# Expert 0's first up product and most of the ranking, placed among attention's last slots

## The diff under test

**The preview** runs one slot earlier in each of its parts: TensorE's last part (`preview_rows`) stands before slot (3, 7)'s first `weigh_v` instead of late in that slot, and VectorE's last part, which names the rows, before that slot's `finish`.

**The first up product** is written out as 8 steps of 3 matmuls (`up_first`): two steps end slot (4, 0), two stand behind slot (4, 1)'s `weigh_v`, one ends that slot, and three follow attention's last `logits`. The first tile's rows are turned in slot (4, 0), the second tile's behind the last step. The bodies `turn_first`, `x_high_first` and `x_low_first` are those of `turn_x`, `x_high` and `x_low`.

**The ranking** of tiles 0 to 17 (`rank`, in four parts, with `rank_count` on TensorE) stands on VectorE in the two shortened slots; `choose`, `count` and `number` then handle only the 6 late tiles with what is known of the 18, and VectorE writes all the one-hot rows, of which ScalarE wrote the first 8 tiles before (1021, 1028).

**The gate columns** come with one DMA into the ring `stage`, issued in the last batch ahead of its stores, and ScalarE spreads them in four quarters in slot (4, 0), one ahead of `x_high_first` and three behind it. The loads of expert 1's weights wait for these.

```diff
@@ -276,6 +276,7 @@
             for p in range(H // 2):
                 sp.wait_ge(s.x_stored[p], 16 * (B - 1))
             sp.sem_inc(s.attended, 1)
+            load_gate2(sp, t, s, w_gate2)
             for p in range(H // 2):
                 store(B - 1, p)
             for p in range(H // 2):
@@ -375,7 +376,15 @@
                     transpose_qk(b, pair, first, units[:1])
                 if has_f:
                     pe.wait_ge(s.pT_moved, 3 * H * b + 2 + 3 * f + 3)
+                    if last and h == 7:
+                        preview_rows(t, s, pe)
                     weigh_v(f % H, range(2, NQ)).then_inc(s.weighed, 1)
+                if not has_h and has_g:
+                    pe.wait_ge(s.xT_moved, 2 * NPR * B)
+                    turn_first(t, s, pe, 0)
+                    rank_count(t, s, pe)
+                if not has_h and not has_g:
+                    up_first(t, s, pe, range(2, 4))
                 if has_g:
                     transpose_p(b, g, 0)
@@ -395,10 +404,8 @@
                     pe.wait_ge(s.heads_done, H * b + g + 1)
                     pe.wait_ge(s.pT_moved, 3 * H * b + 2 + 3 * g + 1)
                     weigh_v(g % H, range(0, 2))
-                if last and h == 4:
+                if last and h == 3:
                     preview_count(t, s, pe)
-                if last and h == 7:
-                    preview_rows(t, s, pe)
@@ -412,9 +419,13 @@
                     transpose_p(b, g, 2)
                 if h % 2 == 1 and has_f:
                     transpose_x(b, h // 2 - 1, turned, 1)
+                if not has_h:
+                    up_first(t, s, pe, range(0, 2) if has_g else range(4, 5))
 
             run_slots(pe, slot)
             logits(B - 1, NPR - 1)
+            up_first(t, s, pe, range(5, 2 * KD))
+            turn_first(t, s, pe, 1)
@@ -482,8 +493,16 @@
                 if has_h and h > 0 and h % 2 == 1 and not first:
 
                     dve.wait_ge(s.x_stored[h // 2], 16 * b)
+                if not has_h and has_g:
+                    dve.wait_ge(s.biased, NS * B + 3)
+                    rank(t, s, dve, 0)
+                if last and h == 7:
+                    dve.wait_ge(s.weighed, H * b + f + 1)
+                    preview(t, s, dve, 7)
                 if has_f:
                     finish(b, f)
+                if not has_h and not has_g:
+                    rank(t, s, dve, 3)
                 if has_g:
                     move_pT(b, g, 0)
                 if first and h == 0:
@@ -494,29 +513,33 @@
                     bias(b, h, 3)
                 if has_g:
                     move_pT(b, g, 1)
+                if last and h == 4:
+                    preview(t, s, dve, 2)
                 if last and h == 5:
-                    preview(t, s, dve, 2)
+                    preview(t, s, dve, 4)
                 if last and h == 6:
-                    preview(t, s, dve, 4)
-                if last and h == 7:
                     preview(t, s, dve, 6)
+                if not has_h and has_g:
+                    x_low_first(t, s, dve)
+                    rank(t, s, dve, 1)
                 if h % 2 == 0 and has_f and not (h == 2 and first):
                     add_logits(b, h // 2 - 2)
                 if has_h:
                     bias(b, h, 4)
                     bias(b, h, 5)
-                if last and h == 4:
                 if last and h == 5:
-                    preview(t, s, dve, 3)
-                if last and h == 6:
                     preview(t, s, dve, 5)
+                if not has_h and has_g:
+                    rank(t, s, dve, 2)
                 if first and h < 2:
 
                     bias_tables(t, s, dve, (range(1, 5), range(5, H))[h])
@@ -567,6 +590,10 @@
                                    bias=t.nmax[:, h % 2, i:i + 1], scale=-1.0).then_inc(s.exped, 1)
                     if i in (1, 3):
                         move_qk(b, pair, units[i // 2:i // 2 + 1])
+                if not has_h and has_g:
+                    spread_gate2(act, t, s, range(0, 1))
+                    x_high_first(t, s, act)
+                    spread_gate2(act, t, s, range(1, 4))
                 if h % 2 == 1 and has_f:
                     move_x(b, h // 2 - 1)
@@ -837,17 +876,133 @@
+def rank(t, s, dve, part):
+
+    n = ET * E
+    lg, chosen = t.logits[:, 0:ET, :], t.onehot[:, 0:n]
+    by_tile = lambda k: t.r[k][:, 0:n].rearrange("p (i e) -> p i e", e=E)
+    by_expert = lambda k: t.r[k][:, 0:n].rearrange("p (e i) -> p e i", e=E)
+    each = lambda a: a.unsqueeze(2).to_broadcast([P, ET, E])
+    best, row = t.c[:, 0, 0:ET], t.c[:, 2, 0:ET]
+    if part == 0:
+        dve.reduce_max(best, lg, AX.X).then_inc(s.early_chain, 1)
+        dve.memset(t.PS[:, 2, n:n + 1], 0.0).then_inc(s.early_chain, 1)
+        dve.memset(t.r[2][:, 0:n], 1.0).then_inc(s.early_chain, 1)
+        dve.wait_ge(s.early_chain, 17)
+        dve.tensor_tensor(by_tile(1), lg, each(best), ALU.is_equal).then_inc(s.early_chain, 1)
+        dve.memset(by_expert(2)[:, :, 0:1], 0.0).then_inc(s.early_chain, 1)
+        dve.wait_ge(s.early_chain, 19)
+        dve.tensor_tensor(by_tile(1), by_tile(1), t.rank_e[:, :].unsqueeze(1).to_broadcast([P, ET, E]), ALU.mult)\
+           .then_inc(s.early_chain, 1)
+        dve.wait_ge(s.early_chain, 20)
+        dve.tensor_reduce(t.c[:, 1, 0:ET], by_tile(1), axis=AX.X, op=ALU.max).then_inc(s.early_chain, 1)
+        dve.wait_ge(s.early_chain, 21)
+        dve.tensor_tensor(chosen.rearrange("p (i e) -> p i e", e=E), by_tile(1), each(t.c[:, 1, 0:ET]),
+                          ALU.is_equal).then_inc(s.early_chosen, 1)
+    if part == 1:
+        dve.wait_ge(s.early_summed, 3)
...
+    if part == 2:
+        dve.wait_ge(s.early_chain, 24)
+        dve.reduce_sum(row, by_tile(1), AX.X).then_inc(s.early_chain, 1)
+        dve.tensor_reduce(t.r[3][:, 0:E], chosen.rearrange("p (i e) -> p e i", e=E), axis=AX.X, op=ALU.add)\
+           .then_inc(s.early_chain, 1)
+        dve.wait_ge(s.early_chain, 26)
+        dve.tensor_copy(t.ri[:, 0, 0:ET], row).then_inc(s.early_chain, 1)
+        dve.tensor_copy(t.known[:, :], t.r[3][:, 0:E]).then_inc(s.early_chain, 1)
+        dve.wait_ge(s.early_chain, 28)
...
+        dve.tensor_copy(row, t.ri[:, 0, 0:ET]).then_inc(s.early_chain, 1)
+        dve.memset(t.r[2][:, 0:(NT - ET + 1) * E], 1.0).then_inc(s.early_chain, 1)
+        dve.memset(t.tb[:, 0:1], 0.0).then_inc(s.early_chain, 1)
+        dve.memset(t.act[:, 1, 0:1], 0.0).then_inc(s.early_chain, 1)
+        dve.wait_ge(s.early_chain, 34)
+    if part == 3:
+        dve.memset(t.r[2][:, 0:(NT - ET + 1) * E].rearrange("p (e i) -> p e i", e=E)[:, :, 0:1], 0.0)\
+           .then_inc(s.early_chain, 1)
+        dve.tensor_tensor(t.ob[0][:, 0:ET, :], t.iota_row[:, :].unsqueeze(1).to_broadcast([P, ET, P]),
+                          row.unsqueeze(2).to_broadcast([P, ET, P]), ALU.is_equal).then_inc(s.early_placed, 1)
+        dve.wait_ge(s.early_chain, 35)
+
+
+def rank_count(t, s, pe):
+
+    n = ET * E
+    pe.wait_ge(s.early_chosen, 2)
+    pe.matmul(t.PS[:, 2, 0:n], t.tri[:, :], t.onehot[:, 0:n], start=True, stop=True)
+    pe.matmul(t.PS[:, 2, n + 1:2 * n + 1], t.ones[:, :], t.onehot[:, 0:n].rearrange("p (i e) -> p e i", e=E),
+              start=True, stop=True).then_inc(s.early_summed, 1)
+
+
+def turn_first(t, s, pe, i):
+
+    st = s.moe[0]
+    pe.wait_ge(st.x_loaded, 16 * i + 16)
+    if i:
+        pe.wait_ge(st.x_split, i)
+    for c in range(KD):
+        last = pe.transpose(t.PS[:, 5, c * P:(c + 1) * P], t.xin[:, c * P:(c + 1) * P], t.ident[:, :])
+    last.then_inc(st.x_turned, 1)
+
+
...
+def up_first(t, s, pe, steps):
+
+    st = s.moe[0]
+    pe.wait_ge(st.x_split, 1)
+    pe.wait_ge(st.w_lo, KD)
+    for k in steps:
+        f, c = k // KD, k % KD
+        w = c * F + f * 512
+        for n, (lhs, part) in enumerate(((t.xTh, 0), (t.xTh, WBUF), (t.xTl, 0))):
+            last = pe.matmul(t.PS[:, f, :], lhs[:, c, :], t.W[:, w + part:w + part + 512],
+                             start=c == 0 and n == 0, stop=c == KD - 1 and n == 2)
+        if c == KD - 1:
+            last.then_inc(st.up_done, 1)
+
+
+    old = ET if known else 0
+    new = nt - old
+    by_act = 0 if known else nt // 3
+    pieces = [(old, nt)] if known else [(by_act, by_act + (nt - by_act) // 2), (by_act + (nt - by_act) // 2, nt)]
...
@@ -1043,9 +1219,11 @@
     def table_rows(pe):
         pe.wait_ge(st.placed, 1)
         pe.wait_ge(st.numbered, 1)
-        for n, (i0, i1) in enumerate([(0, by_act)] + pieces):
+        for n, (i0, i1) in enumerate([(0, old if known else by_act)] + pieces):
             if n:
                 pe.wait_ge(st.placed, 1 + n)
+            elif known:
+                pe.wait_ge(s.early_placed, 4)
             else:
                 pe.wait_ge(st.placed_act, 1)
             for i in range(i0, i1):
...
-DQ = 3 * D // 4
+DQ = D // 4
 
 
 def load_gate2(sp, t, s, w_gate2):
 
-    sp.wait_ge(s.attended, 2)
```

(44 more changed lines are left out.)

145 lines of the change are left out of this document (103 added, 42 removed).

## The program it belongs to

```python
def reference(q, k, v, n_global, n_local, moe_w_gate, moe_w1, moe_w2, moe2_w_gate, ...):
    x = attention(q, k, v)          # q, k, v: (4 batches, 8 heads, 768, 64); causal local band + a few global keys
    x = x.transpose(0, 2, 1, 3).reshape(3072, 512)
    x = moe(x)                      # top-1 of 8 experts
    return moe2(x)                  # the same, with a bias per modality added to the gate's logits

def moe(x, w_gate, w1, w2):         # w1: (8, 512, 1024), w2: (8, 1024, 512)
    logits = x @ w_gate
    idx = argmax(logits)
    gate = softmax(logits)[idx]
    for e in range(8):
        out[idx == e] = gate * (relu(x[idx == e] @ w1[e]) @ w2[e])
```

## Where the time went without the edit

| | us |
|---|---|
| median of 3 runs (1022.69 to 1022.88) | 1022.71 |
| the profiled execution | 1022.77 |
| its span (first to last instruction) | 1021.1 |
| TensorE busy | 960.8 |
| VectorE busy | 606.5 |
| ScalarE busy | 391.2 |
| GpSimd busy | 194.1 |

### Its profile

The page is one execution under the profiler, slowest core; times in us unless marked ns, Lnnn a source line. Parts: engine busy times, 40 slices in busy tenths (PEclk is TensorE's granted clock), DMA queues, the critical chain, the costliest instruction groups (busy, mean ns, idle before and its releaser), DMA issues.

```text
span 1021.1 us, 18835 instructions
## 1 busy us (share of the span) xinstructions
PE 960.8 (94%) x5380; PEld 815.1 (80%) x5381; DVE 606.5 (59%) x1608; ACT 391.2 (38%) x722; POOL 194.1 (19%) x263
## 2 busy tenths in 40 slices
PE   5999999999799999999999999469999999999994
PEld 4999999998677888888888888357888888888883
DVE  5666566667478979888897978772422225222241
ACT  4555555554173524434333333132322224222230
POOL 2002820000013312121221211011211222111110
PEclk9999999999789999999999999769999999999997
DMA  9978975620333525433351515003311115111110
GB/s 164 182 151 200 274 151 98 134 61 16 92 116 119 204 91 185 145 132 123 123 205 42 205 41 206 21 22 125 123 41 41 41 41 205 44 41 41 41 41 10
DMA packets 138556, 110.73 MB, mean 108 GB/s; under 512 B 101855, under 2 KB 114191, under 8 KB 138384
## 3 DMA queue, kind: packets, MB, share of 16 engines
q1 hardware_dynamic: 125952, 74.46, 27.8%
q0 software_dynamic: 11072, 35.69, 10.4%
q10 hardware_dynamic: 1488, 0.04, 0.1%
HBM read 87.36 MB, written 23.33 MB: 108 GB/s over the span
## 4 chain that ended last, share of the span: by engine, by line
PE 69%; DVE 3%; issue 1%; ACT 0%; POOL 0%; DVEq 0%; POOLq 0%
PE PS L1270 30%; PE PS L1290 29%; PE PS L1278 4%; PE PS L1259 2%; PE PS L363 1%; PE PS L1059 0%; PE PS L327 0%; PE PS L1303 0%; DVE val L986 0%; DVE xT_low L1442 0%; DVE ob L954 0%; DVE pT L445 0%; ACT xT_high L1385 0%; PE PS L1307 0%; DVE products L1469 0%
## 5 line engine op out<-in xcount | busy, mean ns | idle before, releaser
L1270 PE MATMUL PS<-W,xT_high 128*128 (+1 forms) x880 | 280.1, 400 | 4.8 <-DVE xT_low L1442 3.9
L1290 PE MATMUL PS<-W,hT_high 128*128 (+1 forms) x848 | 270.9, 400 | 0.0
L1270 PEld LDWEIGHTS PS<-W,xT_high 128*128 128x128 f32 x880 | 163.7, 191 | 37.8 <-issue 3.9
L1290 PEld LDWEIGHTS PS<-W,hT_high 128*128 128x128 f32 x848 | 155.4, 188 | 33.9
L1270 PE MATMUL PS<-W,xT_low 128*128 (+1 forms) x440 | 173.6, 394 | 0.0
L1290 PE MATMUL PS<-W,hT_low 128*128 (+1 forms) x424 | 167.6, 395 | 0.0
L1396 ACT ACTIVATE hT_high<-PS 128x512 fp32r<-128x512 f32 x110 | 59.8, 596 | 273.6 <-PE PS L1278 252.1
L1469 DVE CUSTOM_DVE_ANT_0 products<-y,gate_columns 128x512 f32<-128x512 f32 x224 | 141.1, 687 | 0.1
L1391 ACT ACTIVATE h<-PS 128x512 f32<-128x512 f32 x110 | 65.5, 598 | 164.2 <-PE PS L1270 160.6
L566 ACT ACTIVATE pbuf<-biased_scores,nmax 128x256 f32<-128x256 f32 (+1 forms) x192 | 87.2, 488 | 107.2 <-DVE nmax L436 105.9
L1442 DVE TENSOR_TENSOR xT_low<-PS,xT_high 128x512 fp32r<-128x512 f32 x57 | 39.3, 690 | 145.3 <-ACT xT_high L1385 145.2
(11 more groups left out here) (242 smaller groups left out, 1107.5 us busy)
## 6 DMA issues: line engine op xcount, KB each, us to landing
stage<-in_moe_w_dram SPq DMA_DIRECT2D x80, 512.0 KB, 5.6
mixed<-y POOLq DMA_DIRECT2D x30, 256.0 KB, 2.3
q_rows<-in_q_dram SPq DMA_DIRECT2D x32, 192.0 KB, 3.9
k_rows<-in_k_dram SPq DMA_DIRECT2D x32, 192.0 KB, 4.1
v_rows<-in_v_dram SPq DMA_DIRECT2D x32, 192.0 KB
attended<-x_rows SPq DMA_DIRECT2D x16, 384.0 KB, 3.4
v_before<-in_v_dram SPq DMA_DIRECT2D x32, 150.0 KB
stage<-in_moe_w_dram POOLq DMA_DIRECT2D x8, 512.0 KB, 9.7
```

What stands on the lines that cost most here:

```text
L1270: last = pe.matmul(t.PS[:, f, :], lhs[:, c, :], t.W[:, bass.ds(w + part, 512)], start=c == 0 and n == 0, stop=c == KD - 1 and n == 2)
L1290: last = pe.matmul(t.PS[:, 2, :], lhs[:, c, :], t.W[:, bass.ds(off + (c * D + part), D)], start=c == 0 and n == 0, stop=c == KF - 1 and n ...
```

## On the chip

Change in run time: -0.75%.

The changed kernel takes 1014.79 us (median of 4 runs, 1014.51 to 1016.0); in the same comparison the kernel before took 1022.7. The ratio is 0.9925, with a 95% interval of 0.9908 to 0.9943. So it is faster, by 7.9 us or 0.8%. The forecast was a gain of 11.25 us and 1011.5. The time lies 3.3 us above the forecast and above the forecast's own range (1008.5 to 1014), but inside the stated range, which goes to 1017.5 because it takes in a rival. The profiled execution took 1014.87 us with a span of 1013.2.

What follows compares the result with a forecast made beforehand. TensorE, busy 94% of the span, bounds the kernel. Of 16.45 us lost where attention meets the first mixture, 5.2 remain; the 11.25 gain takes 1022.77 to 1011.5 us, own range 1008.5 to 1014, stated range 1008.5 to 1017.5.

Steps and rivals of the forecast that it cites:

- 16.45 us of waits and slow work: TensorE from 255.8 to 307.6: 8.6 us idle plus 7.85 lost at half clock, the most a reorder can win.
- The preview's term: TensorE's 1.2 us wait in `preview_rows` goes, with the preview one slot earlier; the rest put at zero.
- The up product: First mixture's up product fills TensorE's waits, the clock stays at 1.00 through 280, and 7.85 us go; least sure term.
- the clock falls all the same: Rival: half clock returns near attention's end, costing 2.5 to 9.9 us, in the middle 5.5; 1017 us, chance 0.22.
- The jump: Behind attention: TensorE's 1.58 us stay, and 0.4 is added for VectorE's two jumps.
- The mixture's start: Ahead of the first down product: TensorE waits 1.2 us for `h_low`, a new wait; bounds 0.5 and 2.5.
- `move_pT`: Late attention slots: of TensorE's 2.0 us wait for it, 0.6 is left; bounds 0.2 and 3.
- ScalarE: Placing gate columns and `x_high_first` in its 12.5 us wait costs 0.4 us; bounds 0 and 3.
- The early gather: First mixture's rows land 3.4 us after issue, at about 259, before the first turning at about 261.
- a late xin: Sign of a wrong forecast: gathered rows come late, seen as a TensorE wait ahead of the first turning.
- the second mixture: Its clock's rise may fall earlier or later by up to 1 us, kept for the range.
- The rival of a page: The skill's rule ties clock falls to TensorE idling and would favour the forecast; no chance was lowered by it.

Runs made afterwards that it cites:

- the kernel with the held store: Changed kernel with the store of heads 4 and 5 waiting until the first gather has landed; 1014.44 us, ratio 0.9925.
- the repeat: The changed kernel run once more, unaltered, giving its second trace; 1016.81 us.
- two kernels (1011.7 and 1011.94): Changed kernel with the ranking's last part split, modality moved earlier and four wide matmuls in TensorE's waits, 1011.7 us; changed kernel without general attention path, 1011.94 us.

## Review

### Why the prediction was right, and where it was off

*Where the time is lost, and that the change wins it.* Right. The 16.45 us of waits and slow work were the right account: the gain, 7.63 us at the loop's first tile, came out of it.

*The preview's term.* The wait was forecast to go, and 0.2 of 1.2 us are left, for `pT`. Undersized all the same: alone the move is worth 3 us, 1.4 of it less slow work behind the logits of slot (4, 0) and 0.6 won ahead of slot (3, 6)'s, both put at nothing in this term.

*The up product: the step that failed in size.* "I take it that the clock stays at 1.00 through 280. Then 7.85 us go." The clock did not stay. It fell at 266.3 for 6.8 us of busy time, so 3.4 of the 7.85 us of TensorE's work remained. At the loop's first tile that is worth 2.4 us, by the kernel with the held store; this is the largest part of the 3.3 us between forecast and result, and the late gather is the next, 0.5. With both gone, in that kernel's trace, the loop's first tile starts at 296.76, where the forecast's sum gives 307.58 - 11.25 = 296.33. So the sum was nearly right and the assumption on the clock was not. The rival "the clock falls all the same" named this, with a price of at least 2.5 us; what was paid is that lower end. (The reckoning there says "in the middle 5.5", but the middle of 2.5 and 9.9 is 6.2.) With all eight steps in one block the half clock lasted 13.6 us, which fits that the steps between the slots brought it back early; why it falls, no run shows. That the time lies in the stated range is owed to this rival, which had stretched the range; by the forecast's own range, 1008.5 to 1014, it was missed. The three other executions of the same comparison lie at 1014.51, 1014.7 and 1016.0, and the repeat at 1016.81. The forecast time itself was reached by two kernels (1011.7 and 1011.94), neither of them the changed one.

*The jump.* Forecast 1.58 + 0.4 = 1.98, measured 2.17. The number is near and its reading was not: TensorE's own jump no longer counts, since VectorE's two, 4.2 us, are longer and start earlier. The 0.4 was all that was put for that. The number is near only because the slow clock brought TensorE there late: it is 3.0 to 3.2 us in six other traces of that order, those in which the half clock from 266 on lasted 3.4 us or did not come. The Trainium skill (Advanced Engine Details and Errata, "Control Flow Timing") gives 108 ns for a compare-and-branch; the trace has 4.19 us for VectorE's two, and 0.65 us for the whole gap once the block that they jump over is gone. The measurement decides.

*The mixture's start.* `h_low` was forecast at 1.2 us and is 0.84. *`move_pT`* was forecast at 0.6 and is 1.1; *ScalarE* at 0.4 and is 0, having waited 4.9 us before x_pairT. These nearly cancel.

*The early gather.* Wrong in detail. It was taken to be there at 259 with the 3.4 us of the earlier trace rows; it was issued at 255.0 and took 6.1, because it had been moved into the time of a store. TensorE waited 0.5 us, as "a late xin" in the list of signs. I had reckoned the move past the queue of the first weights and not past what other queues carry at that time.

The whole account, in TensorE's time: 5.2 us of remaining loss were forecast, 16.45 - 7.9 = 8.55 measured, 3.35 more. The terms above give 3.4 + 0.5 (gather) + 0.5 (`move_pT`) + 0.2 (jump) - 0.4 (ScalarE) - 0.4 (`h_low`) = 3.8, which is 0.45 too much. Against it stand the 0.6 us that the move of the preview won ahead of the logits of slot (3, 6): from those of slot (3, 4) it is 15.1 us in the changed kernel and 15.6 before.

*Outside the tail.* The forecast kept 1 us for the second mixture. There the half clock lasted 30.7 us in the kernel before and 27.3 in the changed one, and either length occurs in the variants. Its first up product took 8.28 us before and 7.09 in the changed kernel, and 8.45 in that kernel's second trace, so this moves a single execution by 1.2 to 1.4 us. Behind the loop's first tile the two profiled executions differ by only 0.3 us, so other differences there took most of it back; what they are was not looked for.

*The rival of a page.* The Trainium skill (TensorE: Matmul & The Clock Gate, "HAM oscillation") ties the fall to idle gaps. In the changed kernel the clock fell at 266.3, and no wait of TensorE's from 250 up to there was over 0.5 us. So the rule does not cover this place, as the prediction had it of the kernel before; the second place, at 280, does follow a wait, of 3.0 us in the kernel's second trace. At 266 the rule would have spoken for the forecast, which was the side that failed.
